# Layer 1 of a fused mLSTM and two-layer FFN kernel: both squares on ScalarE, the subtraction on VectorE

### What does this kernel compute?

```python
# attention: B, H, S, D = 4, 8, 768, 40
for t in range(S):
    m_new = np.maximum(f_gate[:, :, t] + m, i_gate[:, :, t])
    f_stab = np.exp(f_gate[:, :, t] + m - m_new)
    i_stab = np.exp(i_gate[:, :, t] - m_new)
    C = f_stab[..., None, None] * C + i_stab[..., None, None] * np.einsum('bhd,bhe->bhde', vt, kt)
    n = f_stab[..., None] * n + i_stab[..., None] * kt
    y[:, :, t] = sigmoid(o_gate[:, :, t]) * (C @ qt) / np.maximum(np.abs(n . qt), 1.0)
# layer 1
h = x @ w_in            # 3072x320 @ 320x2048
r = np.maximum(h, 0.0)
g = r * r
x = g @ w_out           # 3072x2048 @ 2048x320
# layer 2: the same products, with g = where(h > 0, h, exp(min(h, 0)) - 1)
```

### Which lines change?

In layer 1, ScalarE now squares the relu twice, once rounded into `ghi` and once in full into `gfull`. VectorE's multiply out of PSUM is gone, and VectorE makes `glo = gfull - ghi` in its place, which GpSimd did before. The `hps` bank is now released to TensorE by the relu, not by VectorE's multiply, and ScalarE's relu waits for `glo` of two steps before. Layer 2 is as it was.

```diff
@@ gpsimd, layer 1
-                        pool.wait_ge(s["g_ready"], t + 1)
-                        pool.wait_ge(s["ghi_ready"], t + 1)
-                        wait(pool, "g_used", T * (t - GR + 1))
-                        nc.gpsimd.tensor_tensor(glo[t % GR][:], gfull[t % 2], f32(ghi[t % GR][:]), ALU.subtract)\
-                            .then_inc(s["glo_ready"], 1)
@@ scalar, layer 1
                         act.wait_ge(s["h_ps"], t + 1)
-                        wait(act, "g_ready", t - 1)
+                        wait(act, "glo_ready", t - 1)
                         nc.scalar.activation(relu[t % 2], hps[t % 2][:, 0:NT], ACT.Relu).then_inc(s["relu_ready"], 1)
                         act.wait_ge(s["relu_ready"], t + 1)
                         wait(act, "g_used", T * (t - GR + 1))
                         nc.scalar.activation(ghi[t % GR][:], relu[t % 2], ACT.Square).then_inc(s["ghi_ready"], 1)
+                        nc.scalar.activation(gfull[t % 2], relu[t % 2], ACT.Square).then_inc(s["g_ready"], 1)
@@ vector, layer 1
-                        dve.wait_ge(s["relu_ready"], t + 1)
-                        wait(dve, "glo_ready", t - 1)
-                        nc.vector.scalar_tensor_tensor(out=gfull[t % 2], in0=hps[t % 2][:, 0:NT], scalar=0.0, in1=relu[t % 2],
-                                                       op0=ALU.max, op1=ALU.mult).then_inc(s["g_ready"], 1)
+                        dve.wait_ge(s["g_ready"], t + 1)
+                        dve.wait_ge(s["ghi_ready"], t + 1)
+                        nc.vector.tensor_tensor(glo[t % GR][:], gfull[t % 2], f32(ghi[t % GR][:]), ALU.subtract)\
+                            .then_inc(s["glo_ready"], 1)
@@ tensor, first_product
-                wait(pe, "g_ready", t - 1)
+                wait(pe, "relu_ready" if block < BLOCKS else "g_ready", t - 1)
```

### What does the profiler show before the change?

The page is one execution under the profiler, slowest core; times in us unless marked ns, Lnnn a source line. Parts: engine busy times, 40 slices in busy tenths (PEclk is TensorE's granted clock), DMA queues, the critical chain, the costliest instruction groups (busy, mean ns, idle before and its releaser), DMA issues.

```text
span 846.6 us, 15096 instructions
## 1 busy us (share of the span) xinstructions
PE 834.1 (99%) x5568; PEld 821.4 (97%) x5568; DVE 478.1 (56%) x823; ACT 441.2 (52%) x960; POOL 405.3 (48%) x419
## 2 busy tenths in 40 slices
PE   8999999999999999999999999999999999999998
PEld 7888999999999999999999999999999999999998
DVE  5898676665674766655637844344444344444442
ACT  4676564655655655566436554444444444444443
POOL 2697554654554645545436653333334343333332
PEclk6599999999999999999999999999999999999999
DMA  8774543453553444435132300000000000000000
GB/s 248 237 213 123 164 117 107 107 130 89 148 156 91 124 117 108 107 107 146 43 103 69 103 1 2 24 1 24 1 24 1 24 1 24 1 17 9 1 24 24
DMA packets 28257, 66.94 MB, mean 79 GB/s; under 512 B 9400, under 2 KB 15384, under 8 KB 25624
## 3 DMA queue, kind: packets, MB, share of 16 engines
q1 hardware_dynamic: 27608, 64.54, 27.0%
q10 hardware_dynamic: 576, 1.44, 0.5%
HBM read 60.87 MB, written 4.03 MB: 77 GB/s over the span
## 4 chain that ended last, share of the span: by engine, by line
PE 91%; DVE 4%; DMA 1%; issue 1%; POOL 1%; ACT 1%; SPq 0%; DVEq 0%; POOLq 0%
PE hps L937 41%; PE acc L951 39%; PE att L862 4%; PE att L827 2%; PE att L853 2%; PE att L842 1%; PE att L867 1%; DMA raw<-in_qk 1%; DVE gate L622 1%; DVE win L694 1%; PE att L868 1%; POOL wout L384 0%; PE acc L827 0%; DMA m_rows<-x 0%; DVE wts L633 0%
## 5 line engine op out<-in xcount | busy, mean ns | idle before, releaser
L937 PE MATMUL hps<-xth,win 128*128 128x384 f32 x1280 | 349.9, 338 | 1.4 <-DVE hact L802 1.0
L951 PE MATMUL acc<-wout,ghi 128*128 128x320 f32 x1536 | 347.4, 313 | 0.0
L937 PE MATMUL hps<-xtl,win 128*128 128x384 f32 x768 | 259.5, 338 | 0.0
L951 PEld LDWEIGHTS acc<-wout,ghi 128*128 128x128 f32 x1536 | 257.7, 188 | 0.4 <-POOL glo L436 0.3
L951 PE MATMUL acc<-wout,glo 128*128 128x320 f32 x768 | 237.3, 309 | 0.0
L436 POOL TENSOR_TENSOR glo<-hact,ghi 128x384 fp32r<-128x384 f32 x128 | 130.3, 1018 | 218.2 <-ACT ghi L597 218.2
L937 PEld LDWEIGHTS hps<-xth,win 128*128 128x128 f32 x1280 | 229.1, 188 | 2.1 <-issue 2.0
L428 POOL TENSOR_TENSOR glo<-hact,ghi 128x384 fp32r<-128x384 f32 x128 | 132.5, 1036 | 192.1 <-DVE hact L777 191.9
L551 ACT ACTIVATE hact<-hps 128x384 f32<-128x384 f32 x128 | 62.7, 490 | 165.7 <-PE hps L937 165.6
L937 PEld LDWEIGHTS hps<-xtl,win 128*128 128x128 f32 x768 | 144.6, 188 | 0.0
L951 PEld LDWEIGHTS acc<-wout,glo 128*128 128x128 f32 x768 | 144.0, 188 | 0.0
(11 more groups left out here) (136 smaller groups left out, 696.2 us busy)
## 6 DMA issues: line engine op xcount, KB each, us to landing
raw<-in_qk SPq DMA_DIRECT2D x20, 960.0 KB, 7.2
wts<-m_rows SPq DMA_DIRECT2D x24, 512.0 KB, 8.6
kvo<-in_kvo SPq DMA_DIRECT2D x21, 484.0 KB, 7.9
x<-in_w_all SPq DMA_DIRECT2D x12, 352.0 KB, 6.8
wts<-in_w_all SPq DMA_DIRECT2D x12, 352.0 KB, 2.9
q_of_three<-in_q_trios SPq DMA_DIRECT2D x20, 180.0 KB, 2.7
out_x<-hsum SPq DMA_DIRECT2D x16, 160.0 KB, 1.9
x<-in_w_all ACTq DMA_DIRECT2D x4, 352.0 KB, 6.8
```

What stands on the lines that cost most here:

```text
L937: last = nc.tensor.matmul(hps[t % 2][:, 0:NT], win[:, j, w, :], x[:, kk, :], start=(i == 0), stop=(i == len(parts) - 1))
L951: last = nc.tensor.matmul(acc[u][:, 0:DM], g[t % GR][:, cols], wout[:, j, w, :], start=(j == 0 and i == 0), stop=(j == NF - 1 and i == 2))
```

### How fast was the old version?

| what | us |
|---|---|
| median of three runs | 850.2 (846.85 to 851.44) |
| the profiled execution | 848.54, span 846.6 |
| TensorE matmuls busy | 834.1 (99% of the span) |
| VectorE, ScalarE, GpSimd busy | 478.1, 441.2, 405.3 |
| first and last start of the subtraction in layer 1 | 43.8 and 482.8 |

### What was predicted before the run?

TensorE was taken to bound layer 1, so the sum after 100 us was zero; 1 us gained at the start gave 849 us, range 845 to 854, with 0.73 for within 0.5%.

### Did it help?

Run time stayed within half a per cent, down by 0.27%.

The changed kernel takes 847.37 us (median of 20 runs, 845.4 to 853.06), the kernel before 849.99 us (20 runs, 846.85 to 851.64). The ratio is 0.9973 with a 95% interval of 0.9962 to 0.9984: 1.4 to 3.2 us faster, 2.6 us by the medians. The kernel before was also run later beside the experiments, and its 50 runs there have a median of 848.9 us, so against those the gain is 1.5 us. The profiled execution took 846.34 us, with a span of 844.2 us and a mean granted clock of 0.982.

What follows compares the result with a forecast made beforehand.

Steps and rivals of the forecast that it cites:

- TensorE bounds the steady part of layer 1: Layer 1 after 100 us: TensorE busy all 100 us from 200 to 300 us, so the change sums to zero there.
- The subtraction would take VectorE 0.55 to 1.0 us: VectorE's subtraction in each layer-1 step: 0.55 to 1.0 us, the top scaled from 664 ns for 256 columns to 384.
- The earlier release of the PSUM bank: Layer-1 steps: the bank comes free 0.55 us earlier, but TensorE was not waiting for it, so no gain.
- The relief of GpSimd at the start: Start, 40 to 100 us: earlier weight parts and VectorE work save up to 1 or 2 of 4.1 us; 1 counted.
- The way to slower: VectorE waits for both squares, lags at layer 1's start and end: about 860 us; slower by over 0.5% given 0.14.

### Why the prediction came out right, and where its terms were off

**TensorE bounds the steady part of layer 1, so the change is worth nothing after 100 us: right.** From the end of block 0 to the end of the span the kernel before takes 737.6 us and the changed one 737.4 us. The mark between them is the first copy out of an accumulator. With the change in steps 16 to 127 alone that stretch also took 737.4 us, and with it in steps 0 to 15 alone 737.5 us. From 200 to 300 us TensorE is busy for 100 us in both kernels while ScalarE rises from 60.0 to 70.0 us and GpSimd falls from 54.8 to 24.3 us.

**The subtraction would take VectorE 0.55 to 1.0 us: right, near the lower end.** It took 0.63 us on average (median 0.56, longest 1.57 us), and ScalarE's second square 0.51 us. The second product comes three steps behind the first, and that took up the elementwise chain; TensorE never waited for a low part in layer 1.

**The earlier release of the PSUM bank would be worth nothing: right but for a trace.** In the kernel before, TensorE waited 0.3 us for VectorE's multiply once, in step 3, and that wait is gone. With the release kept early and a subtraction's load put back on GpSimd, the kernel took 850.4 us, as slow as before or slower. With the release kept late and GpSimd's subtraction left out of the first 16 steps, it took 844.6 us. The bank does not decide the time.

**The relief of GpSimd at the start would bring 1 us net: the mechanism was right, the term was too small.** The measured gain is 2.6 us (1.4 to 3.2), and 1.5 us against the 50 later runs of the kernel before. This relief is the main cause of the outcome: in the first block GpSimd's queue is late, TensorE waits for what comes out of it, and GpSimd also holds up VectorE. Leaving GpSimd's subtraction out of the first 16 steps of the kernel before gave 4.2 us; putting a similar load back into the changed kernel took it from 847.4 to 850.4 us. The prediction looked for the gain in weight parts and in VectorE's work. TensorE waited for no weight part from 38 us on in either kernel; the rows show GpSimd's own products, and VectorE in a way that the prediction did not name.

The first is GpSimd's own queue. Its timeline in the kernel before (start us, us):

```profile
45.73 1.20 POOL L428 TENSOR_TENSOR glo<-hact,ghi 128x384 fp32r<-128x384 f32 x1
46.88 0.93 POOL L384 TENSOR_TENSOR wout<-x,wout 128x320 fp32r<-128x320 f32 x1
47.77 0.73 POOL L359 TENSOR_TENSOR wv<-x,last 128x328 f32<-128x328 f32 x1
```

and in the changed kernel:

```profile
42.94 0.88 POOL L384 TENSOR_TENSOR wout<-x,wout 128x320 fp32r<-128x320 f32 x1 [1.25 <-ACT wout L494]
43.78 0.79 POOL L359 TENSOR_TENSOR wv<-x,last 128x328 f32<-128x328 f32 x1
```

`wv` of the fourth tile stood behind two subtractions and came at 48.5 us; TensorE had waited 1.16 us for it. Now it is made 4.0 us earlier, 0.9 us of which is that the first step began earlier in this profile. The subtractions cost GpSimd more than their own time: each engine keeps the order of its program, and ahead of the first one, from 40.9 to 43.75 us, GpSimd stood idle for VectorE's multiply. No run separates this waiting from the work itself. Making that one `wv` earlier, with the kernel before otherwise unchanged, did away with this wait too, but TensorE then waited 1.1 us for GpSimd's low part of `q`, and the median fell by only 0.7 us, within its uncertainty. The queue as a whole had to be shortened.

The second is VectorE, which GpSimd holds up. It does so not through a semaphore: from 38 to 110 us VectorE waited only for ScalarE in the kernel before. GpSimd's split of `q` there:

```profile
57.73 2.54 POOL L342 TENSOR_TENSOR q<-raw,q 40x512 fp32r<-40x512 f32 x2
```

and VectorE at the same time and a little later:

```profile
58.34 2.21 DVE L692 TENSOR_TENSOR win<-x,win 128x256 fp32r<-128x256 f32 x1
60.58 1.00 DVE L694 TENSOR_TENSOR win<-x,win 64x128 fp32r<-64x128 f32 x1
...
65.78 0.41 DVE L692 TENSOR_TENSOR win<-x,win 128x256 fp32r<-128x256 f32 x1
```

The same instruction takes 0.41 us at 65.8 us and 2.21 us under GpSimd's `q` work, ending 0.3 us after it.

The same happened where it cost most. The 1.9 us hole of TensorE, from 78 to 80 us, ended with VectorE's copy that completes `x`. In the kernel before, GpSimd and VectorE:

```profile
77.39 2.50 POOL L342 TENSOR_TENSOR q<-raw,q 40x512 fp32r<-40x512 f32 x2
78.69 1.25 DVE L680 COPY x<-x 128x64 f32<-128x64 f32 x1
```

and in the changed kernel:

```profile
72.77 3.23 POOL L342 TENSOR_TENSOR q<-raw,q 40x512 fp32r<-40x512 f32 x2
76.84 0.20 DVE L676 COPY x<-x 128x64 f32<-128x64 f32 x1
```

The split now comes 4.6 us earlier and is over before the copy starts, so the copy takes 0.20 us again, and the hole is 0.38 us. That is 1.05 us of the 1.56 us by which it shrank. All four profiles with the 1.9 us hole show this copy at 1.25 to 1.27 us beside the `q` split, and the two profiles with the change in the first block, as well as the one without GpSimd's first 16 subtractions, show it at 0.20 us behind it.

The Trainium skill, "SBUF — State Buffer", section "Who interferes with whom", says that a VectorE instruction with two SBUF inputs contends with a GpSimd instruction that reads SBUF, and that the later one waits until the first is through. For the subtraction of 256 columns the trace agrees in part: GpSimd's 2.54 us are two instructions, begun at 57.7 and 59.0 us, and VectorE's began during the first but outlasted the second too. Over 30 to 100 us the 128x256 splits fell from a mean of 664 to 597 ns and the 64x128 ones from 956 to 810 ns with the change. Part of the gain was given back: at 56.5 us the changed kernel's copy of 64 columns took 1.72 us in place of 0.20 us, beside GpSimd's `q` split, and TensorE waited 1.24 us for it.

**What the prediction did not have is the clock.** Holes can cost more than their length. Between stretches at the full 2.4 GHz, some executions show one short stretch at 1.2 GHz between 80 and 87 us, behind the hole. The profile with only the one GpSimd instruction moved had it, here with stretches from 76 to 86 and from 80 to 84 us (TensorE's clock is the third number from the end):

```profile
76.00:86.00 10.00, 8.06 (x45) 7.75 (x44) 6.22 (x14) 5.19 (x14) 6.11 (x6) 0.83 0.57 136
80.00:84.00 4.00, 4.00 (x20) 4.00 (x20) 1.83 (x4) 1.44 (x5) 2.71 (x3) 0.61 0.97 224
```

A mean of 0.83 over 10 us is 3.4 us at half speed, 1.7 us lost.

By the mean clock of the runs, 26 of 50 of the kernel before that ran beside the experiments had such a fall (0.994 to 0.998, or 0.976 to 0.980; one run at 0.931 is not counted), against 4 of 20 of the changed kernel. It was 6 of 12 in each of the other two kernels whose profile has the 1.9 us hole (the change kept out of the first block; one GpSimd instruction moved), 10 of 12 with the load put back on GpSimd, and 8 of 9 with one hole stretched to 3.0 us. Where the profile has no hole over 1.6 us it was 2 of 12 (the change in the first block alone) and none of 7 (GpSimd's first 16 subtractions left out).

The counts at 0.980 are less certain than those at 0.998, since the record of the clock at the start differs between executions too. A mean of 1.0 does not say that the start ran at full speed: from 18.8 to 22.1 us the same attention matmul takes 415 ns in a profile that reads 1.00 there and in one that reads 0.50. But among runs whose start is recorded alike the fall stands out: 9 runs of the kernel before with 0.998 took 850.1 to 850.9 us, and 7 with 1.0 took 848.1 to 849.2 us, about 2 us apart. The changed kernel's 4 runs with 1.0 took 847.4 to 848.1 us: without a fall in either, about 0.6 us is left by the medians, which are of different sets of runs.

The sum then closes roughly. Block 0 from its first step lasts 109.0 - 36.3 = 72.7 us before and 106.8 - 35.4 = 71.4 us after, 1.3 us; the rarer fall gives (26/50 - 4/20) x 2 = 0.6 us; 1.9 us in all, within the interval of 1.4 to 3.2 us. The 1.3 us is from one profile each, and not clean: TensorE ran the start of block 0 at half speed for 2.1 us before and 4.2 us after, about 1.0 us of loss more in the changed kernel, and was spared the 0.64 us wait at 41 us for it.

The Trainium skill, "TensorE: Matmul & The Clock Gate", section "Part 1: The HAM clock gate", has the clock at one of two levels by how busy TensorE has been; the half-speed stretches behind the holes agree.

**The way to slower did not come.** VectorE was to fall behind by waiting for both squares. VectorE did wait for the second square, 5.2 us from 30 to 100 us, but this reached TensorE little. From 100 to 480 us VectorE was busy 236.7 us against 241.9 us before, and it made TensorE wait only twice after 60 us in block 0, by 0.38 and 0.45 us; the 1.24 us at 58 us were behind the slow copy beside GpSimd.

What stays open: a fall follows a hole of 1.9 us in only some executions, and no run here tells which. How much of the 2.6 us by the medians is the change and how much the spread between sets of runs of the kernel before (850.0, 849.2 and 848.8 us) is open too; the sum and the later runs speak for 1.5 to 2 us. The runs with the change in only part of the steps have intervals that reach no change; for these the place of the gain rests on the profiles.

### What carries over to other kernels?

A kernel whose bound engine is 99% busy can still gain from moving side work, but only in the stretch where that engine has holes: take the sum there, and put nothing down for the rest. Ask which late product ends each hole and what stands ahead of it in its engine's queue; moving a single instruction passes the wait to the next product of the same queue. GpSimd's work must be counted twice, once in its own queue and once in VectorE's operations that it stretches, and a hole of TensorE may cost more than its length through the clock (3.0 us of waits came to 5.0 us here, of which about 1.4 us is traced to the clock). A small gain should be compared with the kernel before in the same set of runs: here its median moved by 1.2 us between sets.

### What did the runs show of the hardware?

- A VectorE subtraction of 256 columns out of SBUF took 0.41 us at its shortest and 2.21 us beside GpSimd's subtractions out of SBUF. Even a copy of 64 columns went from 0.20 us to 1.25 and 1.72 us.
- A subtraction of 384 columns from two SBUF operands took 0.56 us in the median, the same as one with an operand in PSUM; the worst was 1.57 us.
- Behind a hole of 1.9 us in TensorE's work the granted clock fell to 1.2 GHz for 3.4 us in about half of the executions (by the mean clock, 38 of 74 runs of three kernels); with a hole of 3.0 us in 8 of 9.
- A granted clock that reads 1.00 at the start of an execution need not be one: matmuls there took the same 415 ns as where it read 0.50.
- From the end of block 0 to the end of the span all eight kernels took 737.4 to 737.6 us, so one profile each resolved 0.2 us there, while medians of 12 runs left 1 us open.
